# Two sets of gate taps in batch 0 move to GpSimd, one from VectorE and one from TensorE

**Profiler page.** The page is one execution under the profiler, slowest core; times in us unless marked ns, Lnnn a source line. Parts: engine busy times, 40 slices in busy tenths (PEclk is TensorE's granted clock), DMA queues, the critical chain, the costliest instruction groups (busy, mean ns, idle before and its releaser), DMA issues.

```text
span 536.7 us, 14404 instructions
## 1 busy us (share of the span) xinstructions
PE 529.1 (99%) x5907; PEld 510.5 (95%) x5907; DVE 407.0 (76%) x902; ACT 225.9 (42%) x535; POOL 64.3 (12%) x127
## 2 busy tenths in 40 slices
PE   7999999999999999999999999999999999999997
PEld 6988999899999999999999999999999999999997
DVE  8998899989858688999977488899966474643322
ACT  5655464434354135445563135444653134322221
POOL 1010000000232001333221002233000000000000
PEclk9999999999999999999999999999999999999999
DMA  8778202354212103465523003275320000011200
GB/s 267 244 269 300 71 18 67 114 160 127 84 64 76 40 1 84 105 159 144 147 81 73 31 2 84 82 180 135 83 67 0 31 2 0 16 45 45 60 15 31
DMA packets 59057, 48.32 MB, mean 90 GB/s; under 512 B 36560, under 2 KB 50000, under 8 KB 58736
## 3 DMA queue, kind: packets, MB, share of 16 engines
q1 hardware_dynamic: 52224, 32.16, 21.1%
q0 software_dynamic: 6336, 14.97, 9.1%
q10 hardware_dynamic: 432, 0.27, 0.2%
HBM read 35.84 MB, written 11.53 MB: 88 GB/s over the span
## 4 chain that ended last, share of the span: by engine, by line
PE 90%; DVE 6%; issue 1%; DMA 1%; ACT 1%; DVEq 0%; SPq 0%
PE bank L1281 45%; PE bank L1424 27%; PE bank L1494 2%; PE bank L1384 2%; PE bank L1457 2%; PE evens L1327 2%; PE bank L1409 2%; DVE w_lo L1204 1%; PE evens L1352 1%; PE bank L1404 1%; PE bank L1528 1%; PE bank L1463 1%; PE evens L1317 1%; DMA a_in<-in_alpha_dram 1%; PE bank L1364 1%
## 5 line engine op out<-in xcount | busy, mean ns | idle before, releaser
L1281 PE MATMUL bank<-unT_hi,w_hi 128*128 128x256 f32 x432 | 122.9, 284 | 0.9 <-DVE h_lo L1263 0.7
L1281 PE MATMUL bank<-unT_lo,w_hi 128*128 128x256 f32 x432 | 122.1, 283 | 0.0
L1281 PE MATMUL bank<-unT_hi,w_lo 128*128 128x256 f32 x432 | 121.4, 281 | 0.0
L1263 DVE SCALAR_TENSOR_TENSOR h_lo<-bank,h_hi 128x256 fp32r<-128x256 f32 x144 | 60.2, 418 | 76.5 <-ACT h_hi L958 71.7
L958 ACT ACTIVATE h_hi<-bank 128x256 fp32r<-128x256 f32 x144 | 54.7, 380 | 149.5 <-PE bank L1281 149.3
L1424 PE MATMUL bank<-w_hi,h_hi 128*128 128x384 f32 x288 | 98.6, 342 | 0.0
L1424 PE MATMUL bank<-w_lo,h_hi 128*128 128x384 f32 x288 | 97.6, 339 | 0.0
L1424 PE MATMUL bank<-w_hi,h_lo 128*128 128x384 f32 x288 | 97.2, 338 | 0.0
L1281 PEld LDWEIGHTS bank<-unT_hi,w_hi 128*128 128x128 f32 x432 | 81.2, 188 | 2.5 <-DVE h_lo L1263 1.2
L1281 PEld LDWEIGHTS bank<-unT_hi,w_lo 128*128 128x128 f32 x432 | 81.6, 189 | 0.0
L1281 PEld LDWEIGHTS bank<-unT_lo,w_hi 128*128 128x128 f32 x432 | 81.4, 189 | 0.0
(11 more groups left out here) (211 smaller groups left out, 1059.2 us busy)
## 6 DMA issues: line engine op xcount, KB each, us to landing
w_raw<-in_w_dram SPq DMA_DIRECT2D x2, 2304.0 KB, 10.5
out_dram<-u POOLq DMA_DIRECT2D x18, 192.0 KB, 2.3
turned_blocks<-turned SPq DMA_DIRECT2D x12, 256.0 KB, 2.8
kdT<-turned_blocks SPq DMA_DIRECT2D x48, 64.0 KB, 2.4
v_in<-in_v_dram SPq DMA_DIRECT2D x12, 224.0 KB, 3.1
keyed<-in_v_dram POOLq DMA_DIRECT2D x24, 112.0 KB, 3.0
a_in<-in_alpha_dram POOLq DMA_DIRECT2D x24, 96.9 KB, 2.4
k_in<-in_k_dram POOLq DMA_DIRECT2D x24, 96.0 KB, 2.5
```

Of the source, the lines that this page charges most:

```text
L1263: dve.scalar_tensor_tensor(h_lo[:, f % HBUF, :], ps[:, 0:GW], 0.0, h_hi[:, f % HBUF, :].bitcast(F32), ALU.max, ALU.subtract).then_inc(s_re ...
L1281: last = pe.matmul(ps, l, r, start=(i == 0), stop=(i == len(mms) - 1))
```

**Old kernel.**

| what | before |
|---|---|
| time, median of 3 | 538.78 us |
| the profiled execution: its time | 538.52 us |
| the profiled execution: its span | 536.7 us |
| TensorE busy | 529.1 us (99%) |
| VectorE busy | 407.0 us (76%) |
| ScalarE busy | 225.9 us (42%) |
| GpSimd busy | 64.3 us (12%) |
| TensorE share of the chain of waits | 90% |
| granted clock of TensorE | 1.0 of full speed |

**Reference program.**

```python
def _moe_ref(x, w_val, conv_w, w_out):          # x: (4, 768, 384), conv_w: (5, 384)
    B, S, D = x.shape
    K = conv_w.shape[0]
    xp = np.concatenate([np.zeros((B, K - 1, D), dtype=np.float32), x], axis=1)
    gate_pre = np.zeros((B, S, D), dtype=np.float32)
    for k in range(K):
        gate_pre += conv_w[k][None, None, :] * xp[:, k:k + S, :]
    gate = 1.0 / (1.0 + np.exp(-gate_pre))
    val = x @ w_val
    return (gate * val @ w_out).astype(np.float32)
```

**Patch.** For the opening half in batch 0, blocks 1 (until now TensorE's) and 2 (until now VectorE's) are made on GpSimd. ScalarE makes the first product of each, and GpSimd then does for each of the four other taps a product into a buffer (`rows_turned`, unused at that time) and a sum into `gate`, 16 operations of 128x384 in all, each behind a wait for the one before. ScalarE takes the sigmoid of both afterwards. The loads of the Fourier tables that GpSimd issues come behind this work in its order.

```diff
-TAP_SETS = ((K - 1, 0, HALF), (K - 1, HALF, HALF + 2 * CH), (1, HALF, S), (K - 1, HALF + 2 * CH, S))
-GATES = ((K - 1, 0, 0), (1, 1, 2), (K - 1, 1, 3))
-TAP_BLOCKS = (K - 1, 1)
-EARLY = {2: [("tapa", 0, 0, 0)], 4: [("tapa", 0, 1, 0)], 5: [("tapa", 0, 2, 0)]}
+TAP_SETS = ((1, 0, HALF), (K - 1, 0, HALF), (K - 1, HALF, HALF + 2 * CH), (1, HALF, S), (K - 1, HALF + 2 * CH, S))
+GATES = ((1, 0, 0), (K - 1, 0, 1), (1, 1, 3), (K - 1, 1, 4))
+POOL_SETS = 2
+TAP_BLOCKS = (1, 1)
+EARLY = {2: [("tapa", 0, 0, 0), ("tapa", 0, 1, 0)], 4: [("tapa", 0, 2, 0)], 5: [("tapa", 0, 3, 0)]}
...
-        3: [("wd", 0, 0, 0), ("tapj", 0, 3, 0), ("wdl", 0, 0, 0), ("tapv", 0, 0, 1), ("xlo", 0, 0, 0), ("tapv", 0, 0, 2)],
-        4: [("wd", 0, 1, 0), ("tapj", 0, 4, 0), ("wdl", 0, 1, 0), ("tapv", 0, 0, 3), ("wlo", 0, 0, 0), ("tapv", 0, 0, 4)]
+        3: [("wd", 0, 0, 0), ("tapj", 0, 3, 0), ("wdl", 0, 0, 0), ("xlo", 0, 0, 0)],
+        4: [("wd", 0, 1, 0), ("tapj", 0, 4, 0), ("wdl", 0, 1, 0), ("wlo", 0, 0, 0)]
             + [("sig", 0, 0, 0), ("xlo", 0, 0, 1), ("xlo", 0, 0, 2)],
-        5: [("tapv", 0, 1, t) for t in range(1, TAPS)] + [*x_parts("xhi", 1), ("tapa", 0, 3, 0)]
-            + [("wd", 0, 2, 0), ("tapj", 0, 5, 0), ("wdl", 0, 2, 0)] + [("tapv", 0, 2, 1), *x_parts("xlo", 1)]
-            + [("tapv", 0, 2, 2), ("tapv", 0, 3, 1), ("tapv", 0, 2, 3), ("tapv", 0, 3, 2), ("tapv", 0, 2, 4), ("tapv", 0, 3, 3)]
-            + [("whi", 0, 1, 0), ("tapv", 0, 3, 4)]}
+        5: [("tapv", 0, 2, t) for t in range(1, TAPS)] + [*x_parts("xhi", 1), ("tapa", 0, 4, 0)]
+            + [("wd", 0, 2, 0), ("tapj", 0, 5, 0), ("wdl", 0, 2, 0)] + [("tapv", 0, 3, 1), *x_parts("xlo", 1)]
+            + [("tapv", 0, 3, 2), ("tapv", 0, 4, 1), ("tapv", 0, 3, 3), ("tapv", 0, 4, 2), ("tapv", 0, 3, 4), ("tapv", 0, 4, 3)]
+            + [("whi", 0, 1, 0), ("sig", 0, 1, 0), ("tapv", 0, 4, 4)]}
...
     if b == 0:
-        sch += [("sig", 0, 1, 0), ("sig", 0, 2, 0)]
+        sch += [("sig", 0, 2, 0), ("sig", 0, 3, 0)]
...
+            pool.wait_ge(s_wconv, 16)
+            for i in range(POOL_SETS):
+                m, first, end = TAP_SETS[i]
+                pool.wait_ge(s_tapa, i + 1)
+                for t in range(1, TAPS):
+                    had = 2 * ((TAPS - 1) * i + t - 1)
+                    wait_for(pool, s_tapp, had)
+                    pool.tensor_scalar(rows_turned[:, :], xT[:, m, first + t:end + t], wconv[:, m, t:t + 1], None,
+                                       ALU.mult).then_inc(s_tapp, 1)
+                    pool.wait_ge(s_tapp, had + 1)
+                    pool.tensor_tensor(gate[:, m, first:end], gate[:, m, first:end], rows_turned[:, :],
+                                       ALU.add).then_inc(s_tapp, 1)
...
-                    act.wait_ge(s_tapv, TAPV_AT["tapv", 0, last_set, TAPS - 1] + 1)
+                    if last_set < POOL_SETS:
+                        act.wait_ge(s_tapp, 2 * (TAPS - 1) * (last_set + 1))
+                    else:
+                        act.wait_ge(s_tapv, TAPV_AT["tapv", 0, last_set, TAPS - 1] + 1)
```

More of the change, by code:

```diff
@@ L586, in build @@
         s_tapv = sem("first_batch_taps_added")
+        s_tapp = sem("first_batch_taps_added_by_gpsimd")
         s_sig = sem("first_batch_gate_ready")
```

**Outcome.** Run time stayed within half a per cent, up by 0.46%.

The changed kernel took 540.87 us (median of 6 runs, 540.19 to 542.07) against 538.3 us for the kernel before in the same series (6 runs, 537.81 to 538.9): a ratio of 1.0046 with a 95% interval of 1.0036 to 1.0057. It is slower by 2.6 us. Two of the six runs, 541.72 and 542.07 us, had a granted clock of 0.997 and 0.994 as the mean of the run; the four at 0.999 or 1.0 took 540.19 to 540.9 us, still 1.9 us or more above the median of the kernel before.

What follows compares the result with a forecast made beforehand. TensorE was taken to set the opening stage's pace; of 3.4 us removed only about 1 us was usable before waiting for VectorE, 1.2 us with a little lead: 538.78 - 1.2 = 537.6 us, range 535.2 to 540.4 us.

Steps and rivals of the forecast that it cites:

- VectorE was given back 2.4 us: Opening stage, after 31 us: four multiply-adds of 611 ns removed from VectorE, 2.4 us, behind the three chunks where TensorE is relieved.
- its likeliest case: Opening stage: TensorE uses about 1 us of its relief, 1.2 us with a little VectorE lead, giving 537.6 us.
- their own length should not matter: GpSimd's 16 operations, opening stage: some 16 us for the first 8, from about 26 us until the first sigmoid.
- the 3.4 us taken from TensorE: Diagonal products of three opening chunks: one block less each, 3 x 1.12 = 3.4 us, all on the chain.
- The other side: Opening stage: GpSimd's reads cost VectorE 5 to 6 us, 2 us reaching TensorE: 540.6 us; slower by over 0.2% had chance 0.33.

**Why the prediction was wrong.**

The main cause of the measured outcome: GpSimd's 16 operations read SBUF while VectorE runs operations with two operands in SBUF, and they lengthen these. Leaving the 16 operations out of the changed kernel took it from 540.87 to 537.58 us. Adding 16 such operations to the kernel before, on data that nobody uses, took that one from 538.31 to 542.45 us; 44 memsets in their place, which only write, left it at 538.98 us, within the uncertainty of its ratio (1.0007, 0.999 to 1.0024), and lengthened no operation in the execution that was profiled (538.38 us).

The size of it, from the mean durations up to 62 us in the traces before and after: kd scans 6 x (1365 - 1232) = 0.8 us, qd 6 x (854 - 668) = 1.1, x_lo 6 x (857 - 551) = 1.8, taps of 384 columns 4 x (800 - 611) = 0.8, taps of 256 columns 4 x (690 - 482) = 0.8, state 4 x (432 - 359) = 0.3: 5.6 us in all, 0.35 us for each GpSimd operation. VectorE was given back 2.4 us by the change. By this sum it is 3.2 us worse off (its busy time rose by 3.3 us), and the kernel is 2.6 us slower.

The Trainium skill, on the page "SBUF — State Buffer", section "Who interferes with whom", states that a VectorE instruction with two SBUF inputs contends with a GpSimd instruction that reads SBUF and not with one that only writes it, and that the order of issue decides which of the two is held up. The runs here agree on the first: reads stretched the 1.23 us scan to 1.64 us and more, memsets left it at 1.23 us, and operations with one operand in PSUM kept their 0.35 and 1.21 us. Not every VectorE operation with two operands in SBUF was hit, though: the kd product kept its 0.68 us and the lam scan its 1.23 us.

The step of the prediction that failed: its likeliest case charged VectorE nothing for GpSimd's 16 operations. It treated GpSimd as an engine whose work costs only its own time ("their own length should not matter"), and so the term for lengthened VectorE operations was missing from the sum. The runs showed 5.6 us in that term, more than twice the 2.4 us that VectorE was given back.

Point by point:

- The gain was to be about 1 us of the 3.4 us taken from TensorE, since VectorE has no room in the opening chunks. The runs agree with the mechanism: without GpSimd's operations the chain of waits runs on VectorE until 23.5 us and on TensorE behind it, and the median was 0.8 us below the kernel before (537.58 against 538.34 us, although the interval of the ratio includes no change).
- GpSimd's own length was to be hidden, since some 16 us are there for its first 8 operations. Right: these 8 took from 25.26 to 38.26 us, the sigmoid came at 44.7 us, and ScalarE nowhere waits for GpSimd.
- The forecast of 537.6 us is the time of a kernel whose GpSimd does nothing: 537.58 us was measured when its operations were left out. That the two agree so closely is in part luck: the forecast took a gain of 1.2 us from 538.78 us, while 0.8 us below 538.34 us was measured.
- The other side was seen too: GpSimd's reads hold up operations with two operands in SBUF, 0.3 to 0.4 us for each of 16, 5 to 6 us in all, of which 2 us reach the kernel's time. This happened, with 0.35 us each, 5.6 us in all and 2.6 us in the time. It was put at 540.6 us, but 2 us on top of 538.78 us are 540.8 us; measured were 540.87 us. The upper end of the range, 540.4 us, lay below either. The mechanism was known and priced, and given too little weight.

A misreading after the result belongs here as well. The chain after the change showed two gaps of 1.35 and 1.65 us in TensorE and a lower granted clock behind them, 4 us together, and the first gap began before GpSimd did anything. They looked like the whole loss. But a kernel with TensorE's products put back had no such gap and took 541.21 us, and with two loads cut gaps of only 0.25 and 0.41 us were left and the time was 540.63 us. With or without the gaps, the first product behind the opening stage waited for VectorE's last gate products: 0.74 us in the profile after, 0.77 us in both of these runs. The gaps aren't free either. The profiled execution of the changed kernel, with them, took 541.72 us and that with the loads cut 540.11 us; its two executions with a granted clock of 0.997 and 0.994 took 541.72 and 542.07 us, its four at 0.999 or 1.0 took 540.19 to 540.9 us. By these numbers the gaps and the clock may cost 1 to 2 us in the slower executions, an estimate; the other 1.9 to 2.6 us over the kernel before (538.3 us) are there in the executions with the full clock.

**What to carry to other kernels.**

An idle GpSimd is not free help for a full VectorE: before moving elementwise work to it, list VectorE's operations in that stretch that read two tensors from SBUF, and charge a hold-up for each GpSimd operation that reads SBUF (here 0.35 us on average for operations of 128x384 beside a VectorE that is busy nine tenths of the time, more than the 0.15 us that VectorE was given back for each). If work is moved away from one engine, check that the engine which is busy 95% beside it doesn't become the limit at once. And a gap on the chain of waits is a loss only if the next wait on that engine is not already late; test it by a run that closes the gap. When executions of one kernel differ by more than the change is worth, look at their granted clocks before the medians are compared.

**What the runs showed that was not expected.**

- GpSimd's operations are long and uneven here: a product of 128x384 took 1.24 to 2.09 us and a sum 0.99 to 1.83 us in the changed kernel, 23.6 us for the 16, where VectorE's multiply-add of the same size took 0.61 us for both. GpSimd is delayed by VectorE as VectorE is by GpSimd.
- The kd product, directly behind the qd product on VectorE and also with two operands in SBUF, was never lengthened (682 ns after, 685 before), and neither was the lam scan (1225 ns, 1226 before). Which operations are hit seems to hang on the order in which the two engines alternate; this was not tested.
- TensorE stood still once inside each of two groups of 32 instructions, with no wait in the program, for 1.35 and 1.65 us, and was then granted the lower clock for a part of the stretch from 30 to 40 us (six `wd` instructions in 2.92 us instead of 1.96). Counted in the trace's records of TensorE's instructions, weight loads among them, 705 records stood before the first gap and 961 before the second, 256 apart. The shorter gaps of other runs stood at the same places or 256 further on: 0.33 us behind 961 records (without GpSimd's operations), 0.25 and 0.41 us behind 705 and 1217 (with two loads cut). And behind each of these five gaps TensorE resumed 1.3 to 1.6 us after a DMA packet of 16,384 bytes of the kind "instruction" had ended; in the changed kernel these ended at 21.68 and 29.40 us and TensorE resumed at 23.27 and 30.67 us. The Trainium skill, "Runtime: NRT & Kernel Launch", section "Instruction fetch mechanics", says that instructions are refilled in blocks of 256 and that the cost of crossing into the next one is mostly hidden. The distance agrees; "hidden" does not, in this trace. That late delivery of a block is the cause is what all five gaps fit; no run isolates it.
- The kernel without GpSimd's operations took 536.99 to 538.33 us in eight runs and 541.15 and 542.52 us in two, those with a granted clock of 0.997 and 0.994; one of 19 executions of the kernel before, 542.34 us with 0.994, did the same. What made the clock fall in these three is open: of each kernel one execution was profiled, and none of these. In the profiled execution of the changed kernel the fall came behind the second gap.
